# Two weight sets and two halves of down products: another order of one step in a fused attention and two-layer MLP kernel

## The edit

In steps 1 to 17 of the first layer TensorE issued the gate set, the value set, and both halves of the down products of the step before. Now it issues gate set, first half, value set, second half. SyncE loads the value set of the next step, then both output pieces, then the gate set of the step after; GpSimd and ACT split both output pieces between the two sets of weights. VectorE adds the first half's banks between the last steps of the gating, before the value set's sums, and the second half's banks between the low parts of the hidden tiles; the operands of the middle of a step come among the first additions, those of the end of a step behind all low parts. In step 1 the two matmuls that spread the norm stay where they are, ahead of the second half. The second layer's steps are as before.

```diff
--- before.py
+++ after.py
@@ -369,9 +369,10 @@
                 if t in LOAD_OUT_STEP:
                     load_out(0, LOAD_OUT_STEP[t])
             for n in range(STEPS1 - 1):
+                load_set(2 * n + 3)
                 for c in range(C2):
-                    load_set(2 * n + 3 + c)
                     load_out(n + 1, c)
+                load_set(2 * n + 4)
             for n in range(STEPS1, STEPS):
                 if n + 1 < STEPS:
                     load_set(gate_set(n + 1))
@@ -498,10 +499,9 @@
                 low_in(2 * n + 2)
                 if n:
                     low_out(n, 0)
+                    low_out(n, 1)
                 if n + 1 < STEPS1:
                     low_in(2 * n + 3)
-                if n:
-                    low_out(n, 1)
             for n in range(STEPS1, STEPS):
                 if n + 1 < STEPS:
                     low_in(gate_set(n + 1))
@@ -705,12 +705,13 @@
             end_set(1, 0)
             for n in range(1, STEPS1):
                 r = ROUND_OF[n]
-                for j in range(2):
-                    begin_set(2 * n + j, r)
-                    end_set(2 * n + j, r)
+                begin_set(2 * n, r)
+                end_set(2 * n, r)
                 if n == NORM_STEP:
                     pe.wait_ge(ms_done, B)
                 down2(n - 1, 0)
+                begin_set(2 * n + 1, r)
+                end_set(2 * n + 1, r)
                 if n == NORM_STEP:
                     pe.wait_ge(combined, COMBINED * (2 * n + 2))
                     for half in range(2):
@@ -887,7 +888,8 @@
                 high_in(m + 2)
                 high_sums(m + 2)
                 if n:
-                    high_out(n, 0)
+                    for c in range(C2):
+                        high_out(n, c)
                 next_operands(n, False)
                 for i, tile in enumerate(HIDDEN_ORDER[1]):
                     act.wait_ge(hidden, 4 * n + i + 1)
@@ -898,8 +900,6 @@
                 if n + 1 < STEPS1:
                     high_in(m + 3)
                     high_sums(m + 3)
-                if n:
-                    high_out(n, 1)
 
             def squared_step(n):
 
@@ -1144,12 +1144,16 @@
                 combine(m, C12, gated[:, 2, :], d, u2_sb[:, :])
                 if n == NORM_STEP:
                     newton_part(B - 1, 3)
-                double_silu2(n, 2)
-                double_silu2(n, 3)
+                last = begun_operands(n)[2]
+                for i in range(4):
+                    if n:
+                        add_bank(n - 1, 0, i)
+                    if i < 2:
+                        double_silu2(n, 2 + i)
+                    elif not last:
+                        next_operand(n, True, i - 2)
                 if n == NORM_STEP:
                     newton_part(B - 1, 4)
-                if not begun_operands(n)[2]:
-                    both_halves(n, True)
                 m = 2 * n + 1
                 dve.wait_ge(p1_copied, m + 1)
                 combine(m, U2, u2_sb[:, :], b, p1_sb[:, :])
@@ -1170,15 +1174,9 @@
                 times_value(n, 3)
                 for i in range(4):
                     if n:
-                        add_bank(n - 1, 0, i)
+                        add_bank(n - 1, 1, i)
                     low_hidden(n, i)
-                for i in range(4):
-                    if n:
-                        add_bank(n - 1, 1, i)
-                    if i < 2 and not begun_operands(n)[2]:
-                        next_operand(n, False, i)
-                if begun_operands(n)[2]:
-                    both_halves(n, False)
+                both_halves(n, False)
                 if NORM_STEP < n <= NORM_STEP + KC:
                     scale_batch(B - 1, (n - NORM_STEP - 1,))
 
```

## What the kernel has to compute

```python
def reference(q, k, v, ...):              # (4, 8, 576, 64) each, f32
    o = _attn_ref(q, k, v)                # 4 heads local mask (stride 32), 4 heads strided mask
    x = o.transpose(0, 2, 1, 3).reshape(2304, 512)
    # first layer, w_gate and w_val 512 x 1536, w_out 1536 x 512
    xn = x / np.sqrt(np.mean(x * x, axis=-1, keepdims=True) + 1e-06) * rms_g
    g = xn @ w_gate
    x = (g * (1.0 / (1.0 + np.exp(-g))) * (xn @ w_val)) @ w_out
    # second layer, w_in 512 x 2048, w_out 2048 x 512
    r = np.maximum(x @ w_in, 0.0)
    return (r * r) @ w_out
```

## Baseline

| | |
|---|---|
| time, median of 3 runs | 924.75 us (924.11 to 924.86) |
| profiled execution, its own time | 926.93 us |
| its span in the profile | 925.1 us |
| PE busy | 907.5 us (98%), 5458 matmuls |
| VectorE (DVE) busy | 713.4 us (77%) |
| ScalarE (ACT) busy | 507.3 us (55%) |
| GpSimd (POOL) busy | 718.1 us (78%) |
| granted TensorE clock, mean | 0.998 |

### One profiled run, no edit

The page is one execution under the profiler, slowest core; times in us unless marked ns, Lnnn a source line. Parts: engine busy times, 40 slices in busy tenths (PEclk is TensorE's granted clock), DMA queues, the critical chain, the costliest instruction groups (busy, mean ns, idle before and its releaser), DMA issues.

```text
span 925.1 us, 15692 instructions
## 1 busy us (share of the span) xinstructions
PE 907.5 (98%) x5458; PEld 889.3 (96%) x5458; DVE 713.4 (77%) x1348; ACT 507.3 (55%) x972; POOL 718.1 (78%) x891
## 2 busy tenths in 40 slices
PE   7999988999999999999999999999999999999998
PEld 6888887999999999999999999999999999999998
DVE  6899988788898888788888787866677756565655
ACT  4778755444544444444444456656665657565643
POOL 1565688899999999999999968785878776857661
PEclk9999999999999999999999999999999999999999
DMA  6554302222222222222222212131224222232211
GB/s 183 181 156 155 103 8 85 58 67 65 86 54 72 74 69 75 71 67 72 69 69 69 69 51 86 49 89 47 80 58 146 60 79 59 73 133 69 68 47 69
DMA packets 39536, 74.94 MB, mean 81 GB/s; under 512 B 4513, under 2 KB 6433, under 8 KB 39457
## 3 DMA queue, kind: packets, MB, share of 16 engines
q1 hardware_dynamic: 38944, 73.46, 27.0%
q10 hardware_dynamic: 512, 0.48, 0.2%
HBM read 69.20 MB, written 4.72 MB: 80 GB/s over the span
## 4 chain that ended last, share of the span: by engine, by line
PE 90%; DVE 4%; POOL 2%; issue 2%; DMA 1%; ACT 1%; SPq 0%; DVEq 0%; POOLq 0%; ACTq 0%
PE bank L615 82%; PE bank L535 3%; PE bank L559 2%; PE bank L547 1%; DMA k_sb<-kT 1%; DVE rowmax L950 1%; PE bank L532 1%; POOL sq L450 1%; DVE acc L979 1%; PE bank L570 1%; POOL xa_lo L467 1%; DMA raw_w<-weights 0%; PE bank L587 0%; DVE o_sb L970 0%; PE bank L580 0%
## 5 line engine op out<-in xcount | busy, mean ns | idle before, releaser
L615 PE MATMUL bank<-xa_hi,w_hi 128*128 128x384 f32 x728 | 245.3, 337 | 5.7 <-DVE gated L1095 2.3
L615 PE MATMUL bank<-xa_hi,w_lo 128*128 128x384 f32 x728 | 244.1, 335 | 0.0
L615 PE MATMUL bank<-xa_lo,w_hi 128*128 128x384 f32 x728 | 244.0, 335 | 0.0
L615 PE MATMUL bank<-h_hi,w2o_hi 128*128 128x384 f32 x672 | 224.9, 335 | 0.1
L615 PE MATMUL bank<-h_hi,w2o_lo 128*128 128x384 f32 x672 | 224.5, 334 | 0.0
L615 PE MATMUL bank<-h_lo,w2o_hi 128*128 128x384 f32 x672 | 224.5, 334 | 0.0
L397 POOL TENSOR_TENSOR w2o_lo<-raw_w,w2o_hi 128x256 fp32r<-128x256 f32 x168 | 139.3, 852 | 107.1 <-ACT w2o_hi L794 107.1
L397 POOL TENSOR_TENSOR w_lo<-s_raw,w_hi 128x256 fp32r<-128x256 f32 x240 | 187.7, 811 | 2.8 <-ACT w_hi L806 2.8
L1082 DVE TENSOR_TENSOR acc<-bank,acc 128x384 f32<-128x384 f32 x288 | 157.2, 552 | 38.6 <-PE bank L615 37.3
L397 POOL TENSOR_TENSOR w_lo<-raw_w,w_hi 128x256 fp32r<-128x256 f32 x156 | 127.3, 841 | 24.6 <-ACT w_hi L802 24.6
L615 PEld LDWEIGHTS bank<-xa_hi,w_hi 128*128 128x128 f32 x728 | 137.2, 188 | 9.2 <-issue 4.5
(11 more groups left out here) (82 smaller groups left out, 1540.5 us busy)
## 6 DMA issues: line engine op xcount, KB each, us to landing
raw_w<-weights SPq DMA_DIRECT2D x204, 256.0 KB, 2.7
q_sb<-qT SPq DMA_DIRECT2D x15, 288.0 KB, 3.1
k_sb<-kT SPq DMA_DIRECT2D x30, 144.0 KB, 3.6
v_sb<-v_local SPq DMA_DIRECT2D x8, 390.0 KB, 4.6
out<-acc SPq DMA_DIRECT2D x2, 1536.0 KB, 6.3
v_sb<-v_strided SPq DMA_DIRECT2D x8, 325.0 KB, 4.2
out<-acc SPq DMA_DIRECT2D x2, 384.0 KB, 2.5
out<-acc SPq DMA_DIRECT2D x4, 192.0 KB, 1.9
```

The source lines that it names most:

```text
L615: mm = nc.tensor.matmul(ps[:, 0:width], w[:, col:col + P], x, start=(first and p == 0), stop=(last and p == 2), skip_group_check=True)
```

## Measured

Change in run time: +2.5%.

The changed kernel takes 948.37 us, median of 4 runs (946.44 to 948.73), against 924.62 us before (median of 4): 23.7 us slower. The ratio over the runs is 1.0248, 95% interval 1.0236 to 1.0261 (the medians alone give 1.0257). The profiled execution took 946.44 us, its span is 944.6 us. It is the shortest of the four, while the one profiled before, 926.93 us, lay 2.3 us over its median, so that the two traces differ by only 19.5 us. The prediction was 926.7 us, in a range of 922.5 to 930.5 us.

The account below looks back on a forecast made before the run. TensorE was taken to bound the kernel. Round-end stalls of 4.2 us plus 1.2 us for the norm's spread, less 3.5 us of removed waits, gave about 2 us slower: 926.7 us, range 922.5 to 930.5 us.

Parts of the forecast that it names:

- No matmul is added or removed, so the change can only remove waits or make new ones.: Premise for TensorE, taken as the bound with little idle time where the change acts: 4.6 us between 135 and 160 us.
- just fits: Steps that end no round: VectorE's additions and operands come in time for the gate set, so TensorE does not stall.
- What the change removes, about 3.5 us.: TensorE's waits for first gated tiles, 2.3 us, and round-end waits between down-product halves, 0.4 us three times, should go.
- the value set's waits for the first gated tiles, 2.3 us: All waits of value set products for first gated tiles should go, with half a down product between the sets: 2.3 us.
- 1.2 us at round ends: Second half of the down products no longer waits for the first's accumulation, an estimated 0.4 us at three round ends.
- The matmuls that spread the norm wait for VectorE, 1.2 us.: Step 1: these matmuls directly follow the value set and wait for its last two or three VectorE operations, 1.2 us.
- VectorE stalls TensorE at the end of each round, 3 times 1.4 us.: Round ends: VectorE's work takes 11.0 us, the gate set's sixth product needs it after 9.6 us; 4.2 us in all.

## Afterwards

### Why the prediction was wrong

**The main cause.** In steps 3 to 17 of the first layer the time of a step is set by a ring through three engines: ACT copies the value set's first product, ACT rounds the next gate set's weights, GpSimd makes their low parts, the low parts of two output pieces and the next value set's sums, ACT rounds these sums, and behind that, in ACT's queue, comes the copy of the next gate set's first product; TensorE waits for it, finishes the gate set, does half a down product and begins the value set. One turn takes 24.36 us, TensorE's own work 22.88 us. Over the 15 turns from step 2 to step 17 the trace after is 21.8 us longer than the trace before; the measured loss is 23.7 us. With 1.8 us of GpSimd's work inside the ring left out the kernel took 931.98 us, with 1.6 us of it left out just outside the ring 948.46 us, as much as the changed kernel (948.37 us). With the ring opened at ACT, by putting the copy ahead of the rounding, it took 933.41 us.

**What closed the ring.** Both halves of the change lengthen it. The half down product between the sets puts 24 matmuls (4.15 us) into it: 48 matmuls follow the copy, 8.61 us, where 24 did. The second output piece adds some 1.9 us of GpSimd. The weight order alone left TensorE's step as it was (926.29 us, 0.21% over before). TensorE's order alone cost 45.8 us (970.47 us, measured once), by another wait: the down products then come before GpSimd has the second output piece. The new weight order is needed by the new order of TensorE, and the two together still do not fit.

**"No matmul is added or removed, so the change can only remove waits or make new ones."** Right, and the new wait was missed. The prediction followed TensorE and VectorE and has no term for ACT and GpSimd. TensorE's waits for the weights themselves did not grow (1.0 us in both traces). But the copy that TensorE needs stands in ACT's queue behind an operation on the weights of another set, which waits for GpSimd. The trace before had the warning: ACT waited 3.3 us for GpSimd's sums in a step, and was ready for the copy only 0.67 us before TensorE's product came. The failed step is the one that says that in the steps that end no round the work "just fits": it was worked out for VectorE alone, and the sum put every wait through ACT and GpSimd at nothing, without a reason. In its place the runs show a wait of 1.0 to 1.5 us for ACT's copy in each of steps 3 to 17, and 21.8 us over 15 turns.

**What the change removes, about 3.5 us.** This was the value set's waits for the first gated tiles, 2.3 us, and 1.2 us at round ends. The waits for gated tiles fell to 0.7 us, but that the change did this is not shown. The 0.7 us are in step 0, which the change does not touch. The 1.6 us in step 1, with a granted clock of 0.92 and 0.74 between 150 and 160 us behind it, are in the one profiled execution of the kernel before, which lay 2.3 us over its median; two other kernels that keep TensorE's old order (the one with the weight work alone in the new order, and the kernel before with one rounding moved) show no such wait in step 1. So most of this term rested on one execution. The 1.2 us at round ends were not measured apart.

**The matmuls that spread the norm wait for VectorE, 1.2 us.** They waited 0.9 us.

**VectorE stalls TensorE at the end of each round, 3 times 1.4 us.** The mechanism exists and was in part hidden: in the changed kernel TensorE waited for VectorE's first sum only 0.3 us at the first round end, where it had waited 1.5 us for ACT's copy in the same set, and 1.3 us at the last. With the ring opened at ACT, by putting the copy ahead of the rounding, the waits at the three round ends were 2.1, 0.9 and 1.1 us: 4.1 us, where 4.2 us were forecast. In part that is luck: ahead of the first of them stands a scaling of the norm on VectorE, 1.2 us, that the sum left out and that also stands ahead of waits of 0.8 us in steps 3 and 4. And behind the 2.1 us the granted clock fell to 0.66 for 5 us, so that this turn took 26.77 us instead of 22.88. With GpSimd's work cut inside the ring the waits for VectorE's first sum came to 3.4 us, and most other steps took 23.18 us, 0.3 us too long, by a wait for a later sum of VectorE. So what holds TensorE once the ring is open is VectorE, and the two runs still lie 8.7 and 7.3 us above the kernel before. How much of the 8.7 us belongs to the moved rounding, which cost 7.6 us in the kernel before by itself, stays open. No run opens the ring without moving an operation or leaving work out: the two gave back 15.0 and 16.4 us, and the ring's 21.8 us rest on the trace.

As the Trainium skill says in Perfetto Trace Analysis, Optimization Strategy, one finds the gaps on the engine that matters and the instruction that releases each. The trace agrees: TensorE's 16 gaps of up to 1.5 us are all released by one ACT instruction, on an engine that is busy for 54% of the span.

### What to carry to other kernels

When the order of one engine is changed, follow each thing that it waits for into the queue of the engine that delivers it: what stands ahead of it there, and what does that wait for? Where the path comes back to the engine you started from, add up one turn and compare it with the step. Here the old trace's durations give, as an estimate, 2.5 us on ACT (two copies and two roundings), 13.0 us on GpSimd (5.4 for the gate set's low parts, 3.5 for two output pieces, 4.1 for the sums) and 8.3 us for 48 matmuls: 23.8 us before any hand-over, against a step of 22.9 us. Engines at 54% and 77% busy set the time of a layer in a kernel whose TensorE is busy for 96%. The room there was in the old order is read at the queue and not from these shares: ACT's idle time of 0.67 us ahead of the copy, and the 3.1 us of matmuls until TensorE needs it. With the weight work alone in the new order ACT came late for the product, and TensorE still did not stop.

### What the runs showed of the hardware

Moving one ACT operation by a few microseconds in the kernel before cost 7.6 us, and TensorE had hardly a wait for ACT to show for it: GpSimd waited 0.84 us in a step, and the VectorE operation that combines two tiles in SBUF went from 829 to 1036 ns on average (single ones took 0.55 to 1.11 us in the kernel before), while the same operation with one tile in PSUM kept its 541 ns. The Trainium skill, SBUF — State Buffer, Who interferes with whom, says that a VectorE instruction with two SBUF inputs contends with a GpSimd instruction that reads SBUF. The trace agrees with it as far as these two forms go; another operation with two SBUF inputs, the low parts of the hidden tiles, kept 624 ns, and no run separates this contention from the other effects of the move.

TensorE's waits of 1.0 to 1.5 us, once a step, left the granted clock at 1.00 in the changed kernel. With TensorE's and VectorE's new order alone there were nine waits of about 2.0 us, and six were followed by a stretch at a lower clock, for example 3.3 us at 0.67 and 4 us at 0.85, which is a part of the time at the lower of the two levels (1.2 and 2.4 GHz); three were followed by full clock. Where the clock fell, 132 matmuls took 24.7 to 24.9 us, and 23.3 us where it did not.
